# ScalarE's order in the second half of a step: rounding and cubic term ahead of the copy of the third product

## The chip, the cores and the metric

The kernel runs on one core of a Trainium2 chip. The metric is the device time of one execution in microseconds (us). Five engines take part, each with its own stream of instructions, which it works through in the order in which they are written: TensorE (PE in the profile, its weight loads PEld), VectorE (DVE), ScalarE (ACT), GpSimd (POOL) and SyncE (SP), which issues all the transfers. They meet through semaphores: an instruction waits until a semaphore has reached a count, and raises another one when it is done.

## The reference

Three layers follow each other: a chunked attention (four batches, eight heads, 768 positions), a leaky-ReLU feed-forward layer, and a second feed-forward layer whose activation is a rational function. The change touches only the third layer:

```python
def _moe2_ref(x, w_in, w_out, a, b) -> np.ndarray:
    h = x @ w_in                        # 3072 x 512 times 512 x 2048
    h2 = h * h
    h3 = h2 * h
    P = a[0] + a[1] * h + a[2] * h2 + a[3] * h3
    Q = 1.0 + np.abs(b[0]) * np.abs(h) + np.abs(b[1]) * h2
    g = P / (Q + 1e-06)
    return (g @ w_out).astype(np.float32)
```

Everything is float32. The kernel keeps that precision by splitting each operand into a rounded high part and the remainder (low part), and by making three matmuls of each product: high by high, high by low, low by high.

## The kernel before, in words

The attention and the first feed-forward layer take a little over the first half of the time (they end at about 588 us of the profile). The rest, "stage B", is the third layer.

**Stage B** runs over 48 steps n (`STEPS_B`): six tiles of 512 tokens, eight steps each. In a step TensorE makes two "units" of the hidden layer. A unit k is a 128 x 512 block of h, and h is made by a Strassen-Winograd scheme: seven products P1, P6, P2, P7, P5, P4, P3, in this order, instead of eight (each product six matmuls of 256 columns, lines 850 to 852). The products are added up in two PSUM banks, called `lower` and `upper`, and between them halves of these banks have to be copied or added by other engines:

- `seed_u2` (ACT, line 1077) copies the sum after P1 into the lower bank; P6 waits for it.
- `keep_u2` (ACT, line 1082) copies the sum after P6 into SBUF; P7 waits for it.
- `keep_u3` (ACT, line 1087) copies the sum after P7, "the third product's sum", into SBUF.
- `make_c22` (DVE, line 1432) adds that copy to what P5 has left in the upper bank, and writes the result into the lower bank. **P4 waits for it** (the wait on `c22_ready`).
- `make_c12` (DVE, line 1437) adds the copy of `keep_u2` to the upper bank after P3.

After P4 and P3 the two units of the step are complete in PSUM. Between the products TensorE makes the second matrix product (`gemm2_block`, lines 817 to 819: three matmuls of 512 columns) of units that were finished some steps before (`LAG_B` is 5 units): after P1 two blocks, after P2 one, **after P5 three**, after P3 two.

In step n the units k = 2n-2 and k+1, which TensorE completed in step n-1, go through the activation. For a unit ACT takes |h| (`magnitude`, 1038), a linear term of it (`linear`, 1045), the first term of the numerator (`cubic`, 1052: a[3]*h + a[2]), a reciprocal square root and its square as a first guess of 1/Q (`root`, 1059; `square`, 1064). DVE multiplies and adds (`quadratic` 1391, `correct` 1397, `horner_first` 1407, `invert` 1412, `horner_second` 1417) up to `activate` (1425), which writes `gact`, the activation. Then ACT rounds it to its high part (`round_g`, 1070: `g_hi`), and DVE subtracts that to get the low part (`low`, 1402: `g_lo`). The second matrix product reads both.

The order on DVE in a step is written out by hand; the piece that matters here is, in the middle of the step:

```python
quadratic(k + 1)
correct(k)
low(k - 1)      # waits for round_g(k - 1) of ScalarE
make_c22(n)     # waits for P5 and for keep_u3(n) of ScalarE
horner_first(k + 1)
```

In the steps n = 2, 10, 18, 26, 34 and 42 (`ends`) a finished tile of the output is also taken out of PSUM by four copies on ACT (`save_out`, line 1108; in step 2 `save_y`, line 1096). They are spread over the step.

Of the kernel before, what the change touches and what calls it, by code (L numbers as in the profile page):

```python
# [64 lines left out]
UNITS_B = 2 * STEPS_B  # L65
# [33 lines left out]
def build(nc, groups, weights, coef, ident_in, out):  # L99
# [172 lines left out]
    def out_stores(j, count):  # L272
        return 16 * sum(len(out_rows(m, j)) for m in range(count))
# [5 lines left out]
    def bank_of(k):  # L279
        return (LOWER if k % 2 == 0 else UPPER)[(k // 2) % 2]  # L280
# [96 lines left out]
    with nc.Block() as block:  # L377
# [593 lines left out]
        def _(act):  # L971
# [59 lines left out]
            def magnitude(k):  # L1031

                if k % 2 == 0:
                    act.wait_ge(product_ready[P4], k // 2 + 1)
                else:
                    act.wait_ge(c12_ready, k // 2 + 1)
                act.wait_ge(quad_ready, k)
                nc.scalar.activation(absh, psum[:, bank_of(k), :], ACT.Abs).then_inc(abs_ready, 1)

            def linear(k):  # L1040

                act.wait_ge(abs_ready, k + 1)
                if k >= 2:
                    act.wait_ge(corr_ready, k - 1)
                nc.scalar.activation(quad[k % 2], absh, ACT.Identity, scale=cf[:, 7:8], bias=cf[:, 6:7]
                                     ).then_inc(linear_ready, 1)

            def cubic(k):

                if k >= 3:  # L1050
                    act.wait_ge(gact_ready, k - 2)
                nc.scalar.activation(horner[k % 3], psum[:, bank_of(k), :], ACT.Identity, scale=cf[:, 3:4],
                                     bias=cf[:, 2:3]).then_inc(cubic_ready, 1)

            def root(k):
                act.wait_ge(quad_ready, k + 1)
                if k >= 2:
                    act.wait_ge(inv_ready, k - 1)
                nc.scalar.activation(seed[k % 2], quad[k % 2], ACT.Abs_reciprocal_sqrt,
                                     bias=cf[:, 8:9]).then_inc(root_ready, 1)  # L1060

            def square(k):
                act.wait_ge(root_ready, k + 1)
                nc.scalar.activation(seed[k % 2], seed[k % 2], ACT.Square).then_inc(seed_ready, 1)

            def round_g(k):
                act.wait_ge(gact_ready, k + 1)
                if k >= G_SLOTS:
                    act.wait_ge(g_used, STEPS_A + k - G_SLOTS + 1)
                nc.scalar.copy(g2_hi[:, k % G_SLOTS, :], gact).then_inc(g_hi_ready, 1)  # L1070

            def seed_u2(n):

                act.wait_ge(product_ready[P1], n + 1)
                if n >= 2:
                    act.wait_ge(h_free, STEPS_A + 2 * n - 3)
                nc.scalar.copy(psum[:, LOWER[n % 2], 0:HALF_B], psum[:, UPPER[n % 2], 0:HALF_B]).then_inc(u2_seeded, 1)

            def keep_u2(n):
                act.wait_ge(product_ready[P6], n + 1)  # L1080
                act.wait_ge(c12_ready, n)
                nc.scalar.copy(u2_kept, psum[:, LOWER[n % 2], 0:HALF_B]).then_inc(u2_ready, 1)

            def keep_u3(n):
                act.wait_ge(product_ready[P7], n + 1)
                act.wait_ge(c22_ready, n)
                nc.scalar.copy(u3_kept, psum[:, LOWER[n % 2], 0:HALF_B]).then_inc(u3_ready, 1)

            def save_y(t, d):
                if d == 0:  # L1090
                    act.wait_ge(y_split, COMBOS * t)
                if d < KT - 1:
                    act.wait_ge(y_ready, (KT - 1) * t + d + 1)
                else:
                    act.wait_ge(g_used, NF * t + NF)
                nc.scalar.copy(y[:, d, :], psum[:, ACC_A[d], 0:TILE]).then_inc(y_saved, 1)

            def save_out(m, j):
                if m < 0:
                    save_y(TILES - 1, j)  # L1100
                    return
                if j < OUT_BLOCKS - 1:
                    act.wait_ge(o_ready, (OUT_BLOCKS - 1) * m + j + 1)
                else:
                    act.wait_ge(g_used, STEPS_A + NF * (m + 1))
                if m > 0:
                    act.wait_ge(out_stored[j], out_stores(j, m))
                nc.scalar.copy(ostage[j], psum[:, ACC_B[j], :]).then_inc(o_saved, 1)
# [31 lines left out]
            def step_b(n):  # L1140

                k = 2 * n - 2
                ends = n % PAIRS == 2
                m = n // PAIRS - 1
                if 0 <= k < UNITS_B:
                    magnitude(k)
                    linear(k)
                if 2 <= k < UNITS_B + 2:
                    round_g(k - 2)
                if 0 <= k < UNITS_B:  # L1150
                    cubic(k)
                if n < STEPS_B:
                    seed_u2(n)
                if 0 <= k < UNITS_B:
                    root(k)
                    square(k)
                if ends:
                    save_out(m, 0)
                if 0 <= k < UNITS_B:
                    magnitude(k + 1)  # L1160
                if n < STEPS_B:
                    keep_u2(n)
                if 0 <= k < UNITS_B:
                    linear(k + 1)
                if ends:
                    save_out(m, 1)
                if n < STEPS_B:
                    keep_u3(n)
                if ends:
                    save_out(m, 2)  # L1170
                if 0 <= k < UNITS_B:
                    cubic(k + 1)
                if 1 <= k < UNITS_B + 1:
                    round_g(k - 1)
                if 0 <= k < UNITS_B:
                    root(k + 1)
                if ends:
                    save_out(m, 3)
                if 0 <= k < UNITS_B:
                    square(k + 1)  # L1180
# [25 lines left out]
            for n in range(STEPS_B + 3):  # L1206
                step_b(n)
# [342 lines left out]
```

## Time and profile before

| | |
|---|---|
| time, median of 3 executions | 1126.94 us (1126.05 to 1127.35) |
| the profiled execution: its time | 1124.08 us |
| the profiled execution: span from first to last instruction | 1122.3 us |
| PE busy, share of the span | 99% |
| PEld busy | 92% |
| DVE busy | 70% (8 to 9 tenths of each slice in stage B) |
| ACT busy | 57% (8 tenths of each slice in stage B) |
| granted TensorE clock, mean of the span | 0.998 |
| share of the chain that ended last that is PE | 93% |

The profiled execution took 1124.08 us, of which 1122.3 us lie between the first and the last instruction and 1.78 us around them. A busy share counts the time in which at least one instruction of the engine is shown as running. Matmuls overlap: one of 512 columns is shown with 0.39 us, and the next one starts 0.23 us after it. So on PE the distance between two starts says more than the durations do.

### The profile page before, as it was taken

The page shows a single profiled execution, that of the slowest core. Times are in us where ns is not written, and L with a number is a line of the kernel's source. Part 1 is how long each engine was busy: PE and PEld are TensorE (multiplying, and loading weights), DVE is VectorE, ACT ScalarE, POOL GpSimd, SP SyncE. Part 2 cuts the span into 40 slices and gives each one's busy share as a digit, 9 for nine tenths or more (in the row PEclk, how much of TensorE's full clock was granted, in tenths as well). Part 3 has the DMA queues.
Part 4 walks back from the last instruction along what each step waited for, and adds up shares of the span by engine and source line. Part 5 has one row for each costly group of instructions (what it writes and reads, how often), then busy time and mean ns, then how long its engine had stood idle before and what let it go on. Part 6 is the DMA issues. An engine that isn't in the chain of part 4 may idle for free.

```text
span 1122.3 us, 24187 instructions
## 1 busy us (share of the span) xinstructions
PE 1109.1 (99%) x9363; PEld 1027.7 (92%) x9363; DVE 787.3 (70%) x1354; ACT 635.4 (57%) x1377; POOL 312.0 (28%) x338
## 2 busy tenths in 40 slices
PE   8999999999999999999999999999999999999997
PEld 7999999999999999999999888888888888888886
DVE  5655655756556556464226898988988889898896
ACT  4323343333334333332327888888878888888885
POOL 3991854716547266250500001101100000000000
PEclk9999999999999999999999999999999999999999
DMA  7653474644745536540496364454455445435332
GB/s 266 201 197 95 145 245 146 207 152 129 251 148 189 188 109 212 165 118 1 123 422 265 135 233 138 141 177 159 162 167 181 132 137 201 131 116 187 131 113 95
DMA packets 113138, 188.30 MB, mean 168 GB/s; under 512 B 23552, under 2 KB 54400, under 8 KB 112000
## 3 DMA queue, kind: packets, MB, share of 16 engines
q1 hardware_dynamic: 113024, 186.75, 49.3%
q8 instruction: 75, 1.23, 0.4%
q14 instruction: 39, 0.32, 0.1%
HBM read 135.33 MB, written 51.38 MB: 166 GB/s over the span
## 4 chain that ended last, share of the span: by engine, by line
PE 93%; DVE 2%; ACT 2%; issue 1%; DMA 1%; SPq 0%; ACTq 0%; DVEq 0%
PE psum L791 8%; PE psum L793 8%; PE psum L792 8%; PE psum L850 8%; PE psum L775 8%; PE psum L773 8%; PE psum L774 8%; PE psum L817 7%; PE psum L818 7%; PE psum L819 7%; PE psum L852 7%; PE psum L851 7%; PE psum L735 1%; PE psum L699 1%; DMA spare<-groups_in 1%
## 5 line engine op out<-in xcount | busy, mean ns | idle before, releaser
L850 PE MATMUL psum<-x,w 128*128 128x256 f32 x672 | 194.3, 289 | 2.7 <-DVE psum L1432 2.6
L852 PE MATMUL psum<-x,w 128*128 128x256 f32 x672 | 190.1, 283 | 0.0
L851 PE MATMUL psum<-x,w 128*128 128x256 f32 x672 | 189.9, 283 | 0.0
L791 PE MATMUL psum<-g_hi,w 128*128 128x384 f32 x508 | 174.7, 344 | 0.0
L792 PE MATMUL psum<-g_lo,w 128*128 128x384 f32 x508 | 170.0, 335 | 0.0
L793 PE MATMUL psum<-g_hi,w 128*128 128x384 f32 x508 | 170.0, 335 | 0.0
L1341 DVE TENSOR_TENSOR leaky<-psum,scaled 128x384 f32<-128x384 f32 x128 | 70.8, 553 | 141.3 <-ACT scaled L1023 137.8
L773 PE MATMUL psum<-x_hi,w 128*128 128x384 f32 x504 | 168.6, 335 | 0.2 <-DVE leaky L1341 0.2
L775 PE MATMUL psum<-x_hi,w 128*128 128x384 f32 x504 | 168.7, 335 | 0.0
L774 PE MATMUL psum<-x_lo,w 128*128 128x384 f32 x504 | 168.5, 334 | 0.0
L1023 ACT ACTIVATE scaled<-psum 128x384 f32<-128x384 f32 x128 | 63.4, 495 | 180.9 <-PE psum L775 176.2
L817 PE MATMUL psum<-w,g_hi 128*128 128x512 f32 x384 | 151.8, 395 | 1.5 <-DVE g_lo L1402 1.5
L818 PE MATMUL psum<-w,g_hi 128*128 128x512 f32 x384 | 151.6, 395 | 0.0
L850 PEld LDWEIGHTS psum<-x,w 128*128 128x128 f32 x672 | 127.6, 190 | 26.1 <-DVE psum L1432 19.3
L819 PE MATMUL psum<-w,g_lo 128*128 128x512 f32 x384 | 149.5, 389 | 0.0
L1029 ACT CAST g_hi<-leaky 128x384 fp32r<-128x384 f32 x127 | 65.2, 513 | 130.2 <-DVE leaky L1341 130.2
L1346 DVE TENSOR_TENSOR g_lo<-leaky,g_hi 128x384 fp32r<-128x384 f32 x127 | 96.6, 760 | 53.5 <-ACT g_hi L1029 52.7
L851 PEld LDWEIGHTS psum<-x,w 128*128 128x128 f32 x672 | 127.8, 190 | 5.3
L852 PEld LDWEIGHTS psum<-x,w 128*128 128x128 f32 x672 | 127.8, 190 | 0.0
L640 POOL TENSOR_SCALAR y_parts<-y 128x384 fp32r<-128x384 f32 x32 | 16.4, 512 | 337.7 <-DVE g_lo L1402 162.2
L1402 DVE TENSOR_TENSOR g_lo<-gact,g_hi 128x512 fp32r<-128x512 f32 x96 | 66.1, 689 | 57.1 <-ACT g_hi L1070 57.1
L791 PEld LDWEIGHTS psum<-g_hi,w 128*128 128x128 f32 x508 | 95.4, 188 | 3.8
(130 smaller groups left out, 2314.4 us busy)
## 6 DMA issues: line engine op xcount, KB each, us to landing
w<-w_out_scratch SPq DMA_DIRECT2D x192, 256.0 KB, 3.0
x<-x_in_scratch SPq DMA_DIRECT2D x42, 512.0 KB, 6.1
grp<-groups_in SPq DMA_DIRECT2D x23, 768.0 KB, 5.0
raw<-weights_in SPq DMA_DIRECT2D x64, 256.0 KB, 3.0
w<-w_in_scratch SPq DMA_DIRECT2D x8, 1792.0 KB, 14.4
grp<-groups_in SPq DMA_DIRECT2D x23, 512.0 KB, 5.4
x_in_scratch<-y_parts SPq DMA_DIRECT2D x28, 384.0 KB, 3.5
x_in_scratch<-y_parts SPq DMA_DIRECT2D x28, 256.0 KB, 2.7
```

What stands on the lines that cost most here:

```text
L773: nc.tensor.matmul(bank, hi, x_hi[b][:, k, :], start=(k == 0), stop=False)
L774: nc.tensor.matmul(bank, hi, x_lo[b][:, k, :], start=False, stop=False)
L775: last = nc.tensor.matmul(bank, lo, x_hi[b][:, k, :], start=False, stop=(k == KT - 1))
L791: nc.tensor.matmul(bank, hi, high, start=(f == 0), stop=False)
L792: nc.tensor.matmul(bank, hi, low, start=False, stop=False)
L793: last = nc.tensor.matmul(bank, lo, high, start=False, stop=(f == NF - 1))
L817: nc.tensor.matmul(bank, hi, w_hi, start=(unit == 0), stop=False)
L818: nc.tensor.matmul(bank, hi, w_lo, start=False, stop=False)
L819: last = nc.tensor.matmul(bank, lo, w_hi, start=False, stop=(unit == NF - 1))
L850: nc.tensor.matmul(to, hi, high, start=(i == P1 and k == 0), stop=False, skip_group_check=True)
L851: nc.tensor.matmul(to, hi, low, start=False, stop=False, skip_group_check=True)
L852: last = nc.tensor.matmul(to, lo, high, start=False, stop=(k == 1), skip_group_check=True)
```

## The change

In the second half of ScalarE's step, `round_g(k - 1)` and `cubic(k + 1)` stood behind `keep_u3(n)`, the cubic term first. Now they stand ahead of it, the rounding first. Between them stood one of the copies of `ends` (`save_out(m, 2)`), which stays behind `keep_u3`. Nothing is added or removed, and the other engines' streams stay as they are.

```diff
@@ -1164,14 +1164,14 @@
                     linear(k + 1)
                 if ends:
                     save_out(m, 1)
+                if 1 <= k < UNITS_B + 1:
+                    round_g(k - 1)
+                if 0 <= k < UNITS_B:
+                    cubic(k + 1)
                 if n < STEPS_B:
                     keep_u3(n)
                 if ends:
                     save_out(m, 2)
-                if 0 <= k < UNITS_B:
-                    cubic(k + 1)
-                if 1 <= k < UNITS_B + 1:
-                    round_g(k - 1)
                 if 0 <= k < UNITS_B:
                     root(k + 1)
                 if ends:
```

ScalarE's stream in the second half of a step without output copies, before the change. The names are those of the buffers (`u3_kept` is written by `keep_u3`, `horner` by `cubic`, `g2_hi` by `round_g`, `seed` by `root` and `square`), with the semaphores that each waits for; `product3_ready` is that of P7:

```order
L1038 ACTIVATE absh_76<-psum 128x512 [waits quad_ready,c12_ready]
L1082 COPY u2_kept_86<-psum 128x256 [waits c12_ready,product1_ready]
L1045 ACTIVATE quad1_78<-absh_76,cf_74 128x512 [waits corr_ready,abs_ready]
L1087 COPY u3_kept_87<-psum 128x256 [waits c22_ready,product3_ready]
L1052 ACTIVATE horner0_82<-psum,cf_74 128x512 [waits gact_ready]
L1070 CAST g2_hi_88<-gact_85 128x512 [waits g_used,gact_ready]
L1059 ACTIVATE seed1_80<-quad1_78,cf_74 128x512 [waits inv_ready,quad_ready]
```

The same place with the change:

```order
L1038 ACTIVATE absh_76<-psum 128x512 [waits quad_ready,c12_ready]
L1082 COPY u2_kept_86<-psum 128x256 [waits c12_ready,product1_ready]
L1045 ACTIVATE quad1_78<-absh_76,cf_74 128x512 [waits corr_ready,abs_ready]
L1070 CAST g2_hi_88<-gact_85 128x512 [waits g_used,gact_ready]
L1052 ACTIVATE horner0_82<-psum,cf_74 128x512 [waits gact_ready]
L1087 COPY u3_kept_87<-psum 128x256 [waits c22_ready,product3_ready]
L1059 ACTIVATE seed1_80<-quad1_78,cf_74 128x512 [waits inv_ready,quad_ready]
```

The rounding has moved ahead of the cubic term and both have moved ahead of the copy for which the add of line 1432 waits; the copy now has the rounding's wait for `gact_ready` ahead of it.

The same half of a step with output copies (`ends`), with the change:

```order
L1045 ACTIVATE quad1_78<-absh_76,cf_74 128x512 [waits corr_ready,abs_ready]
L1108 COPY ostage1_91<-psum 128x512 [waits o_ready]
L1070 CAST g2_hi_88<-gact_85 128x512 [waits g_used,gact_ready]
L1052 ACTIVATE horner1_83<-psum,cf_74 128x512 [waits gact_ready]
L1087 COPY u3_kept_87<-psum 128x256 [waits c22_ready,product3_ready]
L1108 COPY ostage2_92<-psum 128x512 [waits o_ready]
L1059 ACTIVATE seed1_80<-quad1_78,cf_74 128x512 [waits inv_ready,quad_ready]
L1108 COPY ostage3_93<-psum 128x512 [waits g_used]
```

Here the third output copy (`ostage2`) used to stand between `keep_u3` and the cubic term, and now stands behind all three.

## Rows read from the trace of the kernel before

**Rows 1.** Page, costliest groups: form, count | busy us, mean ns | idle before, releaser.

```profile
L850 PE MATMUL psum<-x,w 128*128 128x256 f32 x672 | 194.3, 289 | 2.7 <-DVE psum L1432 2.6
L850 PEld LDWEIGHTS psum<-x,w 128*128 128x128 f32 x672 | 127.6, 190 | 26.1 <-DVE psum L1432 19.3
```

**Rows 2.** Waits, 560 to 1100 us: waiter <- releaser: us, times, longest.

```profile
DVE g_lo L1402 <- ACT g_hi L1070: 56.4, 46, 1.4
...
PEld psum L850 <- DVE psum L1432: 19.3, 46, 0.9
```

**Rows 3.** Timeline, PE at P6 of one step: start, duration, engine, line.

```profile
801.66 0.39 PE L819 MATMUL psum<-w,g_lo 128*128 128x512 f32 x1
801.88 0.28 PE L850 MATMUL psum<-x,w 128*128 128x256 f32 x1
802.00 0.28 PE L851 MATMUL psum<-x,w 128*128 128x256 f32 x1
```

**Rows 4.** Timeline, PE at P4 of the same step; in brackets idle before, releaser.

```profile
807.28 0.39 PE L819 MATMUL psum<-w,g_lo 128*128 128x512 f32 x1
...
807.60 0.19 PEld L850 LDWEIGHTS psum<-x,w 128*128 128x128 f32 x1 [0.35 <-DVE psum L1432]
807.60 0.39 PE L850 MATMUL psum<-x,w 128*128 128x256 f32 x1
...
807.83 0.28 PE L851 MATMUL psum<-x,w 128*128 128x256 f32 x1
```

**Rows 5.** Timeline, ACT in the same step.

```profile
800.70 0.36 ACT L1077 COPY psum<-psum 128x256 f32<-128x256 f32 x1
...
803.07 0.82 ACT L1045 ACTIVATE quad<-absh,cf 128x512 f32<-128x512 f32 x1
...
804.92 0.37 ACT L1087 COPY u_kept<-psum 128x256 f32<-128x256 f32 x1 [1.04 <-PE psum L852]
...
805.19 0.79 ACT L1052 ACTIVATE horner<-psum,cf 128x512 f32<-128x512 f32 x1
...
805.87 0.62 ACT L1070 CAST g_hi<-gact 128x512 fp32r<-128x512 f32 x1
...
806.37 0.73 ACT L1059 ACTIVATE seed<-quad,cf 128x512 f32<-128x512 f32 x1
```

**Rows 6.** Timeline, DVE in the same step.

```profile
803.24 0.74 DVE L1425 SCALAR_TENSOR_TENSOR gact<-horner,cf,corr 128x512 f32<-128x512 f32 x1
...
804.53 0.68 DVE L1397 SCALAR_TENSOR_TENSOR corr<-quad,seed 128x512 f32<-128x512 f32 x1
...
806.52 0.69 DVE L1402 TENSOR_TENSOR g_lo<-gact,g_hi 128x512 fp32r<-128x512 f32 x1 [1.30 <-ACT g_hi L1070]
...
807.13 0.42 DVE L1432 TENSOR_TENSOR psum<-psum,u_kept 128x256 f32<-128x256 f32 x1
```

**Rows 7.** Timeline, a step with output copies (n = 18): ACT, PE, DVE.

```profile
782.22 0.59 ACT L1108 COPY ostage<-psum 128x512 f32<-128x512 f32 x1
...
785.32 0.39 PE L819 MATMUL psum<-w,g_lo 128*128 128x512 f32 x1
...
786.12 0.39 PE L850 MATMUL psum<-x,w 128*128 128x256 f32 x1 [0.42 <-DVE psum L1432]
...
786.35 0.28 PE L851 MATMUL psum<-x,w 128*128 128x256 f32 x1
```

**Rows 8.** Timeline, PE: P4 in step n = 2.

```profile
613.29 0.39 PE L850 MATMUL psum<-x,w 128*128 128x256 f32 x1 [0.47 <-DVE psum L1432]
```

**Rows 9.** Timeline, PE: first matmul of P1 in steps n = 3 and n = 47.

```profile
616.21 0.28 PE L850 MATMUL psum<-x,w 128*128 128x256 f32 x1
...
1091.27 0.28 PE L850 MATMUL psum<-x,w 128*128 128x256 f32 x1
```

**Rows 10.** Timeline, behind the last step: ACT and DVE on unit 94.

```profile
1100.74 0.82 ACT L1045 ACTIVATE quad<-absh,cf 128x512 f32<-128x512 f32 x1
...
1101.80 0.68 DVE L1391 TENSOR_TENSOR quad<-quad,absh 128x512 f32<-128x512 f32 x1
```

## The prediction

> **What bounds the kernel now.** The page comes first: PE is shown busy for 99% of the span, and PE makes 93% of the chain that ended last. So an edit on ScalarE can win only what TensorE loses in waiting, and the first question is whether it loses anything. In the costliest groups the matmuls of line 850, the first of each product, have 2.7 us of idle time before them, nearly all put down to line 1432, the add of `make_c22`. The weight loads of the same line have 26.1 us, of which 19.3 us go to that add [rows 1]. Two numbers for one stall, a factor of seven apart. The waits of stage B say how often: 46 times, so once in each step from n = 2 to 47. They also show a second wait of the same count: `low` on DVE waits 46 times for ScalarE's rounding, 56.4 us in all [rows 2].
>
> Third, the timeline, to see what one stall costs. Where P6 follows a block of the second product without a stall, the last matmul of the block starts at 801.66, the first two of P6 at 801.88 and 802.00: 0.34 us for the two distances [rows 3]. At P4 of the same step the three starts are 807.28, 807.60 and 807.83: 0.55 us [rows 4]. The difference, 0.21 us, is what the step loses. Part of it (0.10) shows only at the second matmul: the weight load begins at 807.60, when the add is done, so the first matmul, shown at the same 807.60, really waits for its weights.
>
> The Trainium skill says, in "Perfetto Trace Analysis", section "Identifying the Most-Contended Engine", that matmul busy time is a bad measure of how near a kernel is to its limit, and that the share of weight loading is a good one. By PE's idle time the stall would be worth 2.7 us and by PEld's 19.3 us [rows 1]; the starts lie between, and I go by the starts, since they are when work moves on.
>
> **Who is late at P4.** In the step of [rows 5, 6] P7 is done at 804.92, when `keep_u3` starts after 1.04 us of waiting. Behind it come the cubic term at 805.19 and the rounding at 805.87, which ends at 806.49. `low` on DVE has waited 1.30 us for that; it starts at 806.52, and the add can only follow, at 807.13 to 807.55. P4's weights load at 807.60. The copy that the add needs was ready at 805.29. So the add doesn't wait for its own input but for `low` in front of it, which waits for a rounding that was put behind P7, though `gact`, its input, was done at 803.98 (803.24 + 0.74).
>
> **The change part by part.** The three moved instructions keep their work; what counts is when each can start. I take the distances between starts from [rows 5, 6]: rounding to the next 0.50, cubic term to the next 0.68, `low` to the add 0.61. Those hold for the same instructions in the new order as far as an engine's next start depends on the one before alone.
>
> - The rounding: free to start when `gact` is done, 803.98. `linear` ahead of it started at 803.07 and takes 0.82, so it is out of the way. Start about 804.0, end 804.6.
> - The cubic term: 804.5. Its input in PSUM has been complete since before `magnitude`, so it waits for nothing else.
> - `keep_u3`: 804.5 + 0.68 = 805.2, instead of 804.92. This is the cost of the edit: 0.26 us later, end 805.55.
> - `low`: the rounding is there at 804.6, and DVE is free of `correct` (804.53) about 0.6 later. Start 805.13 instead of 806.52.
> - The add: behind `low`, 805.13 + 0.61 = 805.74; the copy is there at 805.55; P5, six matmuls 0.12 apart after P7's end at 804.92, at about 805.64. So it starts at 805.74, 1.39 us sooner, and ends at 806.16.
>
> TensorE wants P4's weights from 807.28 on. The add is then 1.1 us early, and the 0.21 us are gone.
>
> **Steps with output copies** (n = 10, 18, 26, 34, 42) lose more: 785.32 to 786.35 is 1.03 us for the two distances, 0.69 over the unstalled 0.34 [rows 7]. The second output copy there starts at 782.22. With about 0.5 to the next start, the rounding would be at 782.7, the cubic term at 783.2, `keep_u3` at 783.9 with its end near 784.25, the add from 784.3 to 784.7. The last matmul before P4 starts at 785.32, so it is early by 0.6. The third copy starts 0.9 later than before, and the block that needs its bank stands behind P4 and P3, twelve matmuls on; that is hidden. Step n = 2 has 0.47 idle after a 0.39 matmul [rows 8]; with the second distance of 0.23 that makes 1.09 less 0.34, 0.75.
>
> **Sum.** Forty plain steps at 0.20 (read 0.21; four rounded rows carry about 0.01 to 0.02, and 0.20 is my choice) give 8.0; five steps at 0.69 give 3.45; step 2 gives 0.75: 12.2 us. A check: from P1 of n = 3 to P1 of n = 47 are 475.06 us, 44 steps [rows 9], 10.80 on the mean; without the 39 x 0.20 and 5 x 0.69 in them the step is 10.54.
>
> Behind the last step the end hangs on DVE working through units 93 to 95. There `quadratic` of unit 94 starts at 1101.80, 0.24 after its input was done at 1100.74 + 0.82 [rows 10], because DVE is behind. With DVE a microsecond ahead this delay goes: 0.2 us (estimate). In all 12.4 us: 1124.08 - 12.4 = 1111.7 for a profiled execution like this one. That execution lies 2.9 below the median of the runs, so the median becomes 1126.94 - 12.4 = **1114.5 us**.
>
> **What is late next.** TensorE's other meetings in the step are `seed_u2` (done 801.06, while P6's weights are wanted at 801.66: 0.6 to spare) [rows 3, 5] and the same at P7. Both hang on P4 and P1 of the same round, which move together with TensorE, so the spare time stays. What DVE saves before the add it spends waiting for P3 before `make_c12`, which cannot come sooner than TensorE makes P3. ScalarE ends its step earlier and waits longer for P4. Neither is on TensorE's path.
>
> **Rivals.**
>
> 1. *The stall shrinks but a weight load stays exposed.* If the add came within the last 0.3 us, or if TensorE's wait cost the 0.10 of the second matmul even when its signal is in time, 46 x 0.10 = 4.6 us would remain: 1119. Against it: at P6, which also has a wait ahead of it, the distances show none of it [rows 3].
> 2. *Another gate takes over.* DVE or ScalarE might be bound by their own work and hand the 0.2 us per step on to the next meeting, at P6 or P1: 1126.9, no change. Against it: both engines wait 1.0 and 1.3 us per step in the rows [rows 5, 6], five times what TensorE would gain on them.
> 3. *Slower: the rounding now holds back the copy.* ScalarE works in order, so while `gact` is not done, `keep_u3` stands behind a waiting rounding, and with it the add and P4. The add starts 0.50 + 0.68 + 0.37, some 1.6 us, after `gact`. It passes its old place (807.13) when `gact` ends after 805.55, which is 1.57 us later than the row shows. From there each 0.1 us costs 46 x 0.1 = 4.6 us; 0.1 past it gives 1131.5. For it: the wait is new ahead of `keep_u3`. Against it: 1.57 us is two whole DVE instructions. The Trainium skill states, in "Perfetto Trace Analysis", "Tensor Engine Instruction (MATMUL, LD_WEIGHTS)", that ScalarE and VectorE queues are strictly first in, first out; the trace agrees, with `low` holding back an add that had its input (805.29 against 807.13).
> 4. *The weight loads' idle time is all lost time*: 19.3 us, 1107.6. Against it: the load's 0.35 of idle is more than the 0.21 by which the starts move [rows 4].
>
> **Chances.** My forecast (1113 to 1117) 0.80; rival 1 0.07; rival 2 0.06; rival 3 0.05; rival 4 0.02. A measurement of this kernel tells 0.2% (2.3 us) from no change, and rival 1 lies beyond that: faster 0.89, same 0.06, slower 0.05. The range takes in my case and rival 1, 1112 to 1120.
>
> **What would show it.** In the changed profile the rounding should start about 0.05 us after `gact`, with `keep_u3` 1.2 us behind it; the 46 waits of line 850's loads for line 1432 should be gone, and DVE's 56.4 us before `low` with them, moved to `make_c12` and `quadratic`; ScalarE's wait before `magnitude` should grow by about as much as the one before `keep_u3` shrinks. Successive P1 should be 10.54 us apart, the same in the steps with output copies. It would be wrong if the rounding waits for `gact` well past 804.0 in this step's terms, if DVE does not reach `low` before 805.5, or if a gap of TensorE opens at P6, P7 or P1.

## The result, and the profile after

The changed kernel takes **1113.48 us** (median of 4; 1111.96 to 1115.48), the kernel before 1126.94. The ratio is 0.9883, 95% interval 0.9859 to 0.9907: faster by 1.2%. A fourth execution of the kernel before took 2305.18 us and is in neither the median nor the ratio. The profiled execution went from 1124.08 to 1111.96 us, 12.1 less, and its span from 1122.3 to 1110.2. The forecast was 12.4 less and a median of 1114.5.

First the groups of line 850 after the change, all instructions of the span, with busy us, mean ns and idle time before, as in [rows 1]:

```profile
L850 PEld LDWEIGHTS psum<-x,w 128*128 128x128 f32 x672 | 127.8, 190 | 8.6 <-ACT psum L1077 0.4 <-ACT u_kept L1082 0.3
L850 PE MATMUL psum<-x,w 128*128 128x256 f32 x672 | 189.3, 282 | 0.1
```

The add of line 1432 no longer appears as a releaser. Four waits of the same stretch as [rows 2]:

```profile
ACT absh L1038 <- PE psum L852: 73.7, 42, 2.6
DVE psum L1437 <- PE psum L852: 20.2, 38, 2.6
DVE quad L1391 <- ACT quad L1045: 19.8, 55, 2.1
...
ACT psum L1077 <- PE psum L852: 8.9, 46, 0.5
...
ACT u_kept L1087 <- PE psum L852: 1.6, 1, 1.6
```

Two of the kernel before, for comparison:

```profile
ACT u_kept L1087 <- PE psum L852: 43.7, 42, 1.6
ACT absh L1038 <- PE psum L852: 39.7, 47, 2.6
```

The 46 waits of the weight loads for the add are gone, and so are the 46 of `low` for the rounding. What stands in their place is DVE and ScalarE waiting for TensorE, or DVE for ScalarE, at places where TensorE waits for neither.

One plain step after the change, DVE and ScalarE in order of time (answers to [rows 5, 6]). P1 of this step starts at 794.79, P1 of the step in those rows, in the kernel before, at 799.78:

```profile
794.79 0.28 PE L850 MATMUL psum<-x,w 128*128 128x256 f32 x1
...
799.78 0.28 PE L850 MATMUL psum<-x,w 128*128 128x256 f32 x1
```

The step after the change:

```profile
798.04 0.75 DVE L1425 SCALAR_TENSOR_TENSOR gact<-horner,cf,corr 128x512 f32<-128x512 f32 x1
...
798.82 0.62 ACT L1070 CAST g_hi<-gact 128x512 fp32r<-128x512 f32 x1
...
799.35 0.77 ACT L1052 ACTIVATE horner<-psum,cf 128x512 f32<-128x512 f32 x1
799.54 0.68 DVE L1397 SCALAR_TENSOR_TENSOR corr<-quad,seed 128x512 f32<-128x512 f32 x1
800.02 0.36 ACT L1087 COPY u_kept<-psum 128x256 f32<-128x256 f32 x1
800.14 0.68 DVE L1402 TENSOR_TENSOR g_lo<-gact,g_hi 128x512 fp32r<-128x512 f32 x1
...
800.74 0.42 DVE L1432 TENSOR_TENSOR psum<-psum,u_kept 128x256 f32<-128x256 f32 x1
```

The rounding starts 0.03 us after the end of `gact`, `keep_u3` 1.20 behind it, and the add 5.95 us after P1 (800.74 - 794.79), where it used to start 7.35 after it: 1.40 sooner, 1.39 forecast. TensorE at P4 of this step (answers to [rows 4]):

```profile
802.29 0.39 PE L819 MATMUL psum<-w,g_lo 128*128 128x512 f32 x1
802.52 0.28 PE L850 MATMUL psum<-x,w 128*128 128x256 f32 x1
802.63 0.28 PE L851 MATMUL psum<-x,w 128*128 128x256 f32 x1
```

The two distances are 0.34 us, as at P6 before [rows 3]; they were 0.55. In the step with output copies of [rows 7] they are now 0.34 as well, instead of 1.03:

```profile
781.20 0.39 PE L819 MATMUL psum<-w,g_lo 128*128 128x512 f32 x1
781.43 0.28 PE L850 MATMUL psum<-x,w 128*128 128x256 f32 x1
781.54 0.28 PE L851 MATMUL psum<-x,w 128*128 128x256 f32 x1
```

P1 of the steps n = 3 and n = 47 (answers to [rows 9]):

```profile
615.50 0.28 PE L850 MATMUL psum<-x,w 128*128 128x256 f32 x1
...
1079.55 0.28 PE L850 MATMUL psum<-x,w 128*128 128x256 f32 x1
```

That is where the 12.1 us came from. Both profiled executions come to the first product of stage B at 586.5 (last section). Up to P1 of n = 3 the kernel gained 0.71; the 44 steps take 464.05 instead of 475.06, so 11.01 less; from there to the end of the span it is 30.6 instead of 31.0, so 0.4. The sum is 12.1. All 44 distances from P1 to P1 lie between 10.54 and 10.55.

### The profile page after: what moved, and what is told of

It reads as the page before. It is cut to its first block, busy times and chain, and to the rows that moved or that the text cites. A ratio compares the mean times of both kernels' runs of the same rounds, so it can differ in the third digit from the quotient of the medians.

```text
span 1110.2 us, 24187 instructions
## 1 busy us (share of the span) xinstructions
PE 1097.6 (99%) x9363; PEld 1029.1 (93%) x9363; DVE 790.1 (71%) x1354; ACT 627.1 (56%) x1377; POOL 311.3 (28%) x338
## 4 chain that ended last, share of the span: by engine, by line
PE 96%; DVE 1%; DMA 1%; ACT 1%; issue 1%; POOL 0%; SPq 0%; DVEq 0%; ACTq 0%; POOLq 0%
PE psum L791 9%; PE psum L792 8%; PE psum L793 8%; PE psum L817 8%; PE psum L818 8%; PE psum L775 8%; PE psum L773 8%; PE psum L774 8%; PE psum L819 8%; PE psum L852 7%; PE psum L851 7%; PE psum L850 7%; PE psum L699 1%; PE psum L735 1%; DMA spare<-groups_in 1%
## 5 line engine op out<-in xcount | busy, mean ns | idle before, releaser
L852 PE MATMUL psum<-x,w 128*128 128x256 f32 x672 | 190.0, 283 | 0.0
L852 PEld LDWEIGHTS psum<-x,w 128*128 128x128 f32 x672 | 128.0, 190 | 0.0
L1038 ACT ACTIVATE absh<-psum 128x512 f32<-128x512 f32 x96 | 56.6, 590 | 74.0 <-PE psum L852 73.7
```

What stands on the lines that cost most here:

```text
L852: last = nc.tensor.matmul(to, lo, high, start=False, stop=(k == 1), skip_group_check=True)
```

## Experiments

Two theories stood against each other. **Mine**: the add is late because `low` stands ahead of it on DVE and waits for the rounding, and only what makes the add late for P4 costs anything. **The rivals**: the two moves each save their own length; or ScalarE's order, or its work, sets the step by itself. "P1 to P1" below is the distance of two steps' first matmuls, over the 44 distances from n = 3 to 47.

### The rounding alone

```diff
                 if ends:
                     save_out(m, 1)
+                if 1 <= k < UNITS_B + 1:
+                    round_g(k - 1)
                 if n < STEPS_B:
                     keep_u3(n)
...
                     cubic(k + 1)
-                if 1 <= k < UNITS_B + 1:
-                    round_g(k - 1)
```

> Only the rounding moves ahead of the copy of the third product; the cubic term stays behind it. My theory (P4 waits for the add, the add stands behind the low part on DVE, and that waits for the rounding): the whole gain is there, about 12 us below the kernel before, ratio 0.988 to 0.990, P1 to P1 10.55 us in every step, no wait of line 850's weight loads for line 1432. Rival (the two moves add up, each worth its own length on ScalarE): about half, 1120 to 1121 us, ratio 0.994 to 0.995.

Measured: 1113.73 us, ratio 0.9901 (0.9877 to 0.9926). P1 to P1 is 10.54 to 10.55 in all steps, and no load of line 850 waits for the add. P1 of n = 3 and of n = 47, 464.05 us apart as with both moves:

```profile
617.35 0.28 PE L850 MATMUL psum<-x,w 128*128 128x256 f32 x1
...
1081.40 0.28 PE L850 MATMUL psum<-x,w 128*128 128x256 f32 x1
```

The whole gain, with one of the two moves: the rival that adds lengths falls.

### The cubic term alone

```diff
                 if ends:
                     save_out(m, 1)
+                if 0 <= k < UNITS_B:
+                    cubic(k + 1)
                 if n < STEPS_B:
                     keep_u3(n)
                 if ends:
                     save_out(m, 2)
-                if 0 <= k < UNITS_B:
-                    cubic(k + 1)
                 if 1 <= k < UNITS_B + 1:
                     round_g(k - 1)
```

> Only the cubic term moves ahead of the copy; the rounding stays behind it. My theory: the rounding still waits for P7, but starts 0.68 us earlier than before, right behind the copy; the add then ends about 0.4 us before TensorE has come to P4 in the plain steps, so these lose nothing and P1 to P1 is 10.55; in the six steps with output copies a copy still stands ahead of the rounding, the add ends about 0.4 too late, and 0.3 to 0.5 us is lost in each, 2 us in all: about 10 us below the kernel before, ratio 0.990 to 0.992. Rival (what counts is that the rounding doesn't wait for P7): less than 3 us gained, ratio 0.997 or more. Rival (the two moves add up): about half, ratio 0.994 to 0.995.

Measured: 1117.55 us, ratio 0.9937 (0.9919 to 0.9955). By the ratio alone this is the rival's "about half", and my range was missed. The trace decides it: 39 of the 44 distances are 10.54 to 10.55, five are 10.98 to 10.99, those of the steps with output copies. Lost there is 0.43 to 0.45 each, forecast were 0.3 to 0.5. The sixth, n = 2, lies outside these distances; there the loss is larger than forecast. P4 of that step:

```profile
612.17 0.40 PE L819 MATMUL psum<-w,g_lo 128*128 128x512 f32 x1
612.95 0.39 PE L850 MATMUL psum<-x,w 128*128 128x256 f32 x1 [0.39 <-DVE psum L1432]
613.17 0.28 PE L851 MATMUL psum<-x,w 128*128 128x256 f32 x1
```

The two distances are 1.00 us, 0.66 over the unstalled 0.34, so nearly all of the 0.75 of [rows 8] is left. The step n = 18, in order of time:

```profile
780.30 0.63 ACT L1108 COPY ostage<-psum 128x512 f32<-128x512 f32 x1
...
780.78 0.68 ACT L1070 CAST g_hi<-gact 128x512 fp32r<-128x512 f32 x1
...
781.49 0.69 DVE L1402 TENSOR_TENSOR g_lo<-gact,g_hi 128x512 fp32r<-128x512 f32 x1 [1.13 <-ACT g_hi L1070]
...
782.01 0.39 PE L819 MATMUL psum<-w,g_lo 128*128 128x512 f32 x1
782.10 0.42 DVE L1432 TENSOR_TENSOR psum<-psum,u_kept 128x256 f32<-128x256 f32 x1
782.58 0.19 PEld L850 LDWEIGHTS psum<-x,w 128*128 128x128 f32 x1 [0.60 <-DVE psum L1432]
```

The output copy stands ahead of the rounding, `low` waits 1.13 for it, and the add ends at 782.52, when TensorE has already started its last matmul before P4, at 782.01. So a rounding behind P7 is not by itself a loss: in the plain steps the 0.68 us by which it came sooner were enough.

Why the ratio is off while the steps fit is only in part known. The profiled execution (1114.53) is the fastest of four, and what the other three (1117.29 to 1118.96) lost is in no trace. In the profile, 526.5 us lie between the first product of stage B and the end, against 535.8 before and 523.6 with the change: 9.3 below before and 2.9 above the change (2.2 in the five steps, 0.7 in n = 2). Expected were 10 and 2.

### Only the swap of the two, behind the copy

```diff
                 if ends:
                     save_out(m, 2)
-                if 0 <= k < UNITS_B:
-                    cubic(k + 1)
                 if 1 <= k < UNITS_B + 1:
                     round_g(k - 1)
+                if 0 <= k < UNITS_B:
+                    cubic(k + 1)
```

> The copy stays first; only the rounding and the cubic term behind it change places. My theory: as with the cubic term alone the rounding starts 0.68 us earlier, right behind the copy, and the plain steps lose nothing; in the steps with output copies the cubic term is no longer ahead of it either, the add ends within 0.1 us of the time when TensorE comes to P4, and the loss is 0 to 0.1 each: about 12 us below the kernel before, ratio 0.988 to 0.990. Rival (the rounding must not stand behind P7): ratio 0.997 or more.

Measured: 1113.86 us, ratio 0.9907 (0.9883 to 0.9930). P1 to P1 is 10.54 to 10.55 in the plain steps and at most 10.57 in the others. With nothing moved past `keep_u3` at all, the gain is there.

### The add ahead of the low part, on DVE

```diff
                     quadratic(k + 1)
                     correct(k)
-                if k >= 1:
-                    low(k - 1)
                 if n < STEPS_B:
                     make_c22(n)
+                if k >= 1:
+                    low(k - 1)
```

> ScalarE's order is that of the kernel before; on DVE the add of line 1432 goes ahead of the low part, so it needs only its own input and P5. My theory: the add starts when P5 is done, the stall at P4 is gone in all steps, about 12 us below the kernel before, ratio 0.988 to 0.990, though DVE still waits about 1 us per step for the rounding, now behind the add. Rival (ScalarE's order itself is the bound, DVE's place doesn't matter): no change, ratio 0.998 or more.

Measured: 1114.87 us, ratio 0.9910 (0.9893 to 0.9927), P1 to P1 10.54 to 10.55 in all steps. ScalarE's order is that of the kernel before. P1 of n = 3 and of n = 47, again 464.05 us apart:

```profile
617.90 0.28 PE L850 MATMUL psum<-x,w 128*128 128x256 f32 x1
...
1081.95 0.28 PE L850 MATMUL psum<-x,w 128*128 128x256 f32 x1
```

A plain step:

```profile
802.33 0.37 ACT L1087 COPY u_kept<-psum 128x256 f32<-128x256 f32 x1 [1.04 <-PE psum L852]
...
803.05 0.43 DVE L1432 TENSOR_TENSOR psum<-psum,u_kept 128x256 f32<-128x256 f32 x1 [0.38 <-PE psum L852]
803.27 0.62 ACT L1070 CAST g_hi<-gact 128x512 fp32r<-128x512 f32 x1
...
803.93 0.69 DVE L1402 TENSOR_TENSOR g_lo<-gact,g_hi 128x512 fp32r<-128x512 f32 x1 [0.44 <-ACT g_hi L1070]
```

ScalarE still waits 1.04 us for P7 before the copy, as in [rows 5], and `low` still waits for the rounding, but the add is ahead and waits only for P5. ScalarE's order as such is not the bound; the add's place behind a waiting instruction was. DVE's wait came out at 0.44 us in this step (21.6 us for 44 waits in all), not at the 1 us that I expected.

### Both

The changed kernel, with the edit on DVE as well.

> The changed order on ScalarE and, on DVE, the add ahead of the low part. My theory: each of the two takes away the same stall of 0.20 us per step, and TensorE then has nothing left to wait for in a step, so the two don't add: P1 to P1 10.55 us, within 0.3% of the changed kernel, ratio 0.987 to 0.991. Rival (each shortens a chain that still sets the step): a further 5 us or more, ratio 0.985 or less.

Measured: 1111.98 us, ratio 0.9881 (0.9859 to 0.9904), P1 to P1 10.54 to 10.55. The two cures don't add: the steps are as long as with either, and the stall of P4 is gone once.

The ratios of the rounding alone, the swap and the add ahead (0.9901, 0.9907, 0.9910) all lie a little above the 0.988 to 0.990 that I expected. The profiles agree better where only stage B is counted, from its first product to the end of the span: 535.8 us before, 523.6 with the change, 523.7 with the rounding alone, 526.5 with the cubic term alone, 523.8 with the swap, 523.7 with the add ahead, 523.6 with both. What is left of the differences between these spans was made before stage B, where the kernels run the same instructions.

### How late may the copy be

Four kernels delay the rounding, the cubic term and the copy in the changed kernel by an idle copy of growing length; here the third (the line numbers of the other functions move by 2 to 8):

```diff
+                if 3 <= n < STEPS_B:
+                    nc.scalar.copy(idle_work[:, 0:1408].rearrange("p (r c) -> p r c", r=4),
+                                   absh[:, 0:352].unsqueeze(1).broadcast_to([P, 4, 352])).then_inc(idle_done, 1)
+                    act.wait_ge(idle_done, 2 * n - 5)
+                    nc.scalar.copy(idle_work[:, 0:384].rearrange("p (r c) -> p r c", r=1),
+                                   absh[:, 0:384].unsqueeze(1).broadcast_to([P, 1, 384])).then_inc(idle_done, 1)
                 if 1 <= k < UNITS_B + 1:
                     round_g(k - 1)
```

> The changed kernel, with an idle copy of 1024 columns in SBUF on ScalarE ahead of the rounding in each step from n = 3 to 47 (work that nothing reads; about 0.95 us, scaled from 0.50 for 512 columns). It delays the rounding, the cubic term and keep_u3 by d = 0.95. My theory (only what comes too late for P4 costs): from the rows of the changed kernel the loss per step is d - 1.53 in the plain steps and d - 0.65 in the five with output copies: nothing in the 40 plain ones (P1 to P1 10.55), 0.3 in the five, 1.5 us over the changed kernel in all. Rival (ScalarE's order passes any delay of the copy on to TensorE): 45 x 0.95 = 43 us. Rival (slower as soon as the copy stands behind the place it had, 0.3 us after its place in the changed kernel less what was won): 45 x 0.65 = 29 us.

> The same with 1408 columns, d about 1.3 us. My theory: the plain steps still lose nothing (P1 to P1 10.55), the five with output copies 0.65 each, 3 us over the changed kernel. Rivals: 58 us, or 45 us.

> The same with 1408 columns and then, behind a wait for them, 384: d about 1.9 us. My theory: the plain steps now lose 0.35 to 0.4 (P1 to P1 10.9 to 10.95), the five others about 1.25; 20 to 22 us over the changed kernel, so it is slower than the kernel before. The wait of line 850's weight loads for line 1432 is back in each step from n = 3. If ScalarE's own work were the bound, P1 to P1 would stretch by d less ScalarE's idle time of 1.8 us per step, 0.1 us.

> The same with 1408 and 704 columns: d about 2.2 us. My theory: 0.65 to 0.7 in the plain steps (P1 to P1 11.2), about 1.55 in the five others; 34 to 36 us over the changed kernel.

Measured, one execution each beside 1125.39 for the kernel before; d is the time from the start of the idle work to that of the rounding in a plain step, the losses are the typical P1 to P1 of each kind of step less 10.55:

| columns | d, us | loss, plain step | loss, output copies | time, us |
|---|---|---|---|---|
| none (the change) | 0 | 0 | 0 | 1111.96 |
| 1024 | 0.94 | 0.00 | 0.36 | 1113.96 |
| 1408 | 1.26 | 0.00 | 0.68 | 1119.35 |
| 1408 + 384 | 1.81 | 0.33 | 1.23 | 1133.74 |
| 1408 + 704 | 2.08 | 0.59 | 1.49 | 1148.64 |

The loss begins at d = 1.48 in the plain steps (1.81 - 0.33; 1.49 by the last row) and at about 0.6 in the others; forecast were 1.53 and 0.65. Beyond it each 0.1 us of delay costs 0.1 per step. Nearly a microsecond of added work in each of 45 steps cost 2 us, not 43. As whole times, forecast were 1.5, 3, 20 to 22 and 34 to 36 us over the changed kernel; measured are 2.0, 7.4, 21.8 and 36.7. The second misses, but 2.9 of its 7.4 us were made before stage B and 1.1 behind P1 of n = 47. Over the 44 distances the four lost 1.8, 3.4, 19.4 and 31.0. The last two fall short of the forecast there, because the idle work came out shorter than the 1.9 and 2.2 us assumed; 4.0 of the 36.7 us, too, were made before stage B. A plain step of the third kernel (L1072 is the rounding, L1089 the copy, L1440 the add, L852 P4's first line):

```profile
809.57 0.51 ACT L1173 COPY idle_work<-absh 128x384 f32<-128x384 f32 x1
...
809.99 0.62 ACT L1072 CAST g_hi<-gact 128x512 fp32r<-128x512 f32 x1
...
811.18 0.36 ACT L1089 COPY u_kept<-psum 128x256 f32<-128x256 f32 x1
...
811.64 0.43 DVE L1440 TENSOR_TENSOR psum<-psum,u_kept 128x256 f32<-128x256 f32 x1 [0.31 <-ACT u_kept L1089]
811.68 0.39 PE L821 MATMUL psum<-w,g_lo 128*128 128x512 f32 x1
812.13 0.19 PEld L852 LDWEIGHTS psum<-x,w 128*128 128x128 f32 x1 [0.49 <-DVE psum L1440]
```

Now the add does wait for its own input, the copy (0.31), and P4's weights for the add. That is the rival in which the change makes the kernel slower, made to happen: with d = 1.81 it is 8 us slower than before.

## Why the prediction was right, point by point

- **What TensorE loses at P4** (0.20 in a plain step, 0.69 with output copies, 0.75 in n = 2, 12.2 in all). Right, each term a little high: with the stall gone the 44 distances shrink by 11.01 (forecast 39 x 0.20 + 5 x 0.69 = 11.25), by 0.19 in a plain step and 0.68 with output copies, and P1 of n = 3 comes 0.71 sooner. The idle time of the matmuls (2.7 us) and that of the weight loads (19.3 us, rival 4) were both wrong as a price; the distance of the starts was right. The reading that the 0.10 at the second matmul belongs to the stall holds too: it went with it. So the warning of the Trainium skill ("Perfetto Trace Analysis", "Identifying the Most-Contended Engine") against matmul busy time agrees with this trace: PE was shown 99% busy before and is now, with 12 us less.
- **Who is late** (the add behind `low`, `low` behind the rounding). Shown from both ends: the add moved ahead of `low` cures it without any change on ScalarE, and the rounding alone cures it without any on DVE.
- **The new order's times.** The rounding was to start with `gact`, the cubic term 0.50 later (measured 0.53), `keep_u3` 0.68 later (0.67), the add 1.39 sooner (1.40), 1.1 before TensorE comes to P4 (802.29 - 801.16). One term was mis-sized, without effect on the time: `keep_u3` was to come 0.26 later and came 0.09 later (800.02 - 794.79 = 5.23 after P1, against 804.92 - 799.78 = 5.14), because `gact`, which the prediction left where it was, itself ended 0.2 sooner (4.00 after P1, against 4.20).
- **What is late next.** ScalarE's wait before `magnitude` grew by 34.0 us (39.7 to 73.7) while the one before `keep_u3` shrank by 42.1 (43.7 to 1.6); the prediction named only these two. The rest went to 46 new waits before `seed_u2`, 8.9 us in all. Of DVE's 56.4 us, some 33 came back before `make_c12` and `quadratic`, not all as forecast; part of the rest is that the steps are shorter. The step of 10.55 us shows that TensorE waits for none of these.
- **The end behind the last step** (0.2, an estimate). From P1 of n = 47 to the end 0.4 was gained, of which 0.2 is that step's own stall. `quadratic` of unit 94, the last line here, follows its input by 0.03 us (1089.67 after 1088.82 + 0.82), where it was 0.24 late [rows 10]:

```profile
1088.82 0.82 ACT L1045 ACTIVATE quad<-absh,cf 128x512 f32<-128x512 f32 x1
...
1089.67 0.69 DVE L1391 TENSOR_TENSOR quad<-quad,absh 128x512 f32<-128x512 f32 x1 [0.33 <-ACT quad L1045]
```

- **The rivals.** No weight load stays exposed (0.34 at P4, as at P6). No other gate took over (10.55 everywhere). The wait for `gact` ahead of the copy costs nothing here, 0.03 us, and would from a delay of about 1.5 us on in a plain step; the prediction put the point where the kernel is as slow as before at 1.57, and by the runs with idle work a plain step is there at about 1.7 (1.48 + 0.20, an estimate).
- **What was luck.** The profiled execution was forecast at 1111.7 and took 1111.96. That needed more than the right stall: other profiled executions came to stage B up to 4 us later than these two (last section). The forecast median hangs in the same way on how the executions scatter.
- **What the prediction did not say**: that the change is more than is needed. Three of the four smaller edits take away all or nearly all of the stall, and the cubic term alone 9.3 of the 12.1 us, since a plain step lacked only about 0.2 us, and even the swap behind the copy brings the rounding forward by 0.68, the distance of the cubic term that was ahead of it.

## What to carry to other kernels

When an engine waits for an instruction, look at what stands in front of that instruction on its own engine, and compare the time at which its inputs were there with the time at which it started; the late one may be a bystander. Price a stall of TensorE by the distances of matmul starts against an unstalled place of the same kind, not by idle time. And work out by how much the signal is late and how much each edit brings: beyond the first few tenths of a microsecond nothing more was to be had, and nearly a microsecond could be given back for almost nothing.

## What the runs showed of the hardware

Executions of one kernel scattered by several us (1111.96 to 1115.48 for the change, 1114.53 to 1118.96 for the cubic term alone). In most of the slower ones the mean granted clock was lower: at 1.0 the changed kernel took 1111.96 and 1112.3, at 0.997 it took 1114.66 and 1115.48. The traces show where such a difference arises, but not that the clock makes it. The first matmul of line 850 (L852 in the last kernel), to which all come by the same instructions, in the kernel before, the changed one, the one with the add ahead and the third with idle work:

```profile
586.53 0.28 PE L850 MATMUL psum<-x,w 128*128 128x256 f32 x1
...
586.54 0.28 PE L850 MATMUL psum<-x,w 128*128 128x256 f32 x1
...
588.94 0.28 PE L850 MATMUL psum<-x,w 128*128 128x256 f32 x1
...
588.38 0.28 PE L852 MATMUL psum<-x,w 128*128 128x256 f32 x1
```

So up to 2.4 us of difference had been made among these four before the first instruction that differs, and 4.0 us in the fourth kernel with idle work, which comes there at 590.53. In these profiles the granted clock was below full speed only near the start, if at all. From 10 to 20 us and from 20 to 40 us it was 0.86 and 0.98 in the kernel before, 1.00 and 1.00 in the changed one, 0.73 and 0.96 in the one with the add ahead, and 1.00 and 1.00 in the third with idle work. The kernel before thus had the lower clock and came to stage B no later than the changed one, and the third with idle work came 1.8 us later at full clock. A lower granted clock alone therefore doesn't explain the delay; what does stays open. Where differences of a few us are to be told apart, distances inside the stage are the sharper measure: the changed kernel and four of the others agree there within 0.2 us.
